# Attention on one core: a ring of three decay pieces loaded ahead of the copies, a ScalarE relu in place of VectorE's minimum, integer turns, and half of the log steps on VectorE

## The chip, the core and the metric

One core of a Trainium2 chip runs the whole program in one launch. Its engines are TensorE (PE, with its weight loads as PEld), VectorE (DVE), ScalarE (ACT), GpSimd (POOL) and SyncE (SP, which here only issues transfers); ACT and POOL issue transfers too. The metric is the device time of one execution in microseconds (us), the median of the runs; lower is better.

## The reference

The reference is an attention layer with a decaying complex state, followed by two mixture-of-experts layers. Only the first layer is touched:

```python
mag = np.sqrt(a_re * a_re + a_im * a_im)
scale = np.minimum(mag, 0.999) / (mag + 1e-06)
a_re_n, a_im_n = (a_re * scale, a_im * scale)
for t in range(S):                       # S = 768, B = 4, H = 8, D = 48
    new_re = ar * S_re - ai * S_im       # ar, ai: a_re_n, a_im_n at t
    new_im = ar * S_im + ai * S_re
    S_re, S_im = (new_re + k[t] v[t]^T, new_im)
    y[t] = q[t] @ S_re
```

Everything is float32. y then goes through the gate and the experts.

## The kernel before, in words

The loop over t is replaced by chunks of 128 positions. For each of the NC = 6 chunks the kernel needs, for each position and channel, the running product of the decays: its size (exp of a running sum of logarithms, the "levels") and its angle (the "phases", a running sum of arctangents). Queries and keys are multiplied by size, cosine and sine; then products of 96-row blocks on TensorE give the scores, the causal mask is applied, and rows and states follow.

**Layout.** A chunk is 128 partitions x 1536 columns, worked on in two halves g = 0, 1 of 768 columns. Wherever the text says "half", it is one of these.

**One chunk of decays, n, in order.** SP loads `are` and `aim` (`load_decays`, L256 to L261). ACT squares both (`squares`, L519 and L520, of a_im into the tile `t1`); POOL adds them (`magnitude`, L393; VectorE does so for the first two chunks). ACT takes the logarithm of a_re (L529) and of the squared size (`log_mags`, L536), then exponentials (`inverses`, L543 and L547) that give 1/a_re and 1/size, and a small correction logarithm (`corrections`, L554). VectorE takes min(half the logarithm, log 0.999) (`halves_`, L1202); POOL subtracts the correction from it (`log_steps`, L400; VectorE for chunk 0, L1248). VectorE makes the tangent (`tangents`, L1240, L1241, L1164), ACT the arctangent (`angles`, L563) and its division by 2 pi (L565). VectorE scans the angles (`phases`, L1178), rounds them to whole turns by adding and subtracting a large constant (L1181), subtracts the turns (L1184) and carries the last column over (L1186); the next half's scan waits for that. It scans the log steps (`levels`, L1193). ACT makes sines and cosines (`waves`, L573 to L578) and exponentials (`decays`, L588 into `ep`, L590 into `en`). VectorE multiplies everything (`products`, L1210, L1256, L1218). SP copies the products of cosines into the layout TensorE reads (`pack`, L282, 22 transfers for a chunk), POOL those of sines (L409, 22 transfers).

**What overlaps what.** The 24 steps s = 0 to 23 (four batches for each chunk) run scores (PE, L860, after `end_decays`, L836 to L841, in the first step of a chunk), masks (VectorE, L1272, two for each step), key copies (ACT, L611), outer products (L872), rows (L887, L893), the state's add (VectorE, L1292 or L1297) and update (L1305), the row copies (ACT L619, L627) and the logits (L1312). While steps of chunk n - 1 run, VectorE and ACT work on chunk n. Their orders are written out by hand: each engine has one stream of small units, and each step takes a fixed number of them (`fill`). VectorE's are 4 before the masks and 4 after the update in a chunk's first step, and so on, 24 for a chunk.

**SP's queue in order for chunk n:** 11 copies for half 0, 11 for half 1, then both halves of decays n + 2, then queries, keys and values of chunk n + 1. So the decays of chunk n + 2 stand behind the 22 copies of chunk n. ACT's squares of chunk n + 1 stand in its stream between the angles and the waves of chunk n.

## Time and profile before

| | us |
|---|---|
| median of three runs | 859.66 (857.15 to 862.06) |
| span of the profiled execution | 877.7 |
| intervals 1 to 5 | 40.1, 38.0, 39.6, 39.5, 39.9 |
| attention, until the routing begins on VectorE | 0 to 270.6 |
| routing and experts | the rest |

Interval n is the time from SP's first copy of chunk n - 1 to its first copy of chunk n; in it the decays of chunk n are made and the steps of chunk n - 1 run. The copies of chunk 0 begin at 35.1 us.

Of the profiled execution the span is the only time that is given; it is from its first to its last instruction. A row of a timeline is: start in us, duration in us, engine (with q: its queue of transfers), line, operation, output <- input and shapes, count; in brackets how long the engine had been idle before it, and what ended the idle time. An instruction's duration contains the time for which it was held up after it was issued.

### The profile page before, as it was taken

The numbers are of one execution on the slowest core, as the hardware profiler recorded it, in microseconds if no ns is written. First come the engines' busy times: TensorE is split into PE (matmuls) and PEld (weight loads), VectorE is DVE, ScalarE is ACT, GpSimd is POOL, SyncE is SP. The second block draws the span as 40 slices with busy tenths as digits, with TensorE's granted clock in tenths as the row PEclk, the third lists the DMA queues.
The fourth block names the chain that finished last, engine by engine and source line by source line (L and its number), as shares of the span: only waits on it lengthen the run. The fifth ranks groups of instructions, "written<-read, shape, count | busy, mean of one in ns | idle before, by whom it ended". The sixth has DMA issues, their size and how long they took to land.

```text
span 877.7 us, 15041 instructions
## 1 busy us (share of the span) xinstructions
PE 744.6 (85%) x5483; PEld 554.5 (63%) x5483; DVE 466.8 (53%) x1248; ACT 320.2 (36%) x589; POOL 216.0 (25%) x280
## 2 busy tenths in 40 slices
PE   0086988899984279999999999999869999999997
PEld 0075978888883245555565655566536788877885
DVE  6979999999945746555464646463303500000000
ACT  7889898987611011111112121112111222222221
POOL 0345564745251010201111111112612210000000
PEclk9999899888986569997999999999969999999999
DMA  8294966868451313222140505063332899988991
GB/s 284 61 275 99 274 154 219 189 214 215 118 138 28 116 57 111 89 75 97 33 166 28 171 28 171 28 243 127 124 104 80 307 362 372 322 310 301 326 325 59
DMA packets 93100, 149.24 MB, mean 170 GB/s; under 512 B 21781, under 2 KB 70577, under 8 KB 92272
## 3 DMA queue, kind: packets, MB, share of 16 engines
q1 hardware_dynamic: 65584, 116.12, 39.8%
q0 software_dynamic: 11328, 23.80, 9.4%
q10 hardware_dynamic: 16128, 8.52, 3.5%
q8 instruction: 37, 0.61, 0.3%
q14 instruction: 23, 0.19, 0.1%
HBM read 112.58 MB, written 19.93 MB: 151 GB/s over the span
## 4 chain that ended last, share of the span: by engine, by line
PE 64%; DVE 12%; issue 6%; DMA 5%; SPq 5%; ACT 5%; another core or an unknown queue 1%; POOL 1%; ACTq 0%; DVEq 0%; POOLq 0%
PE bank L975 15%; PE bank L988 14%; PE bank L1093 9%; PE bank L1102 9%; PE bank L927 6%; SPq L282 5%; DMA arena<-in_a_im 3%; PE bank L860 2%; PE bank L1012 2%; DMA arena<-sorted 2%; PE bank L964 1%; DVE arena L1178 1%; DMA arena<-arena 1%; PE bank L1001 1%; DVE arena L1193 1%
## 5 line engine op out<-in xcount | busy, mean ns | idle before, releaser
L975 PE MATMUL bank<-arena 128*128 128x384 f32 x384 | 145.7, 514 | 0.0
L988 PE MATMUL bank<-arena 128*128 128x384 f32 x384 | 142.1, 505 | 0.0
L860 PE MATMUL bank<-arena 96*128 96x224 f32 (+1 forms) x384 | 89.5, 397 | 16.6 <-ACT arena L611 9.6
L1093 PEld LDWEIGHTS bank<-arena 128*128 128x128 f32 x816 | 94.1, 192 | 5.4 <-ACT arena L767 0.9
L1093 PE MATMUL bank<-arena 128*128 128x128 f32 x816 | 94.7, 275 | 0.7 <-ACT arena L767 0.7
L1102 PE MATMUL bank<-arena 128*128 128x384 f32 x272 | 93.4, 486 | 0.0
L860 PEld LDWEIGHTS bank<-arena 96*128 96x128 f32 x384 | 79.9, 228 | 21.0 <-issue 14.7
L409 POOL DMA_DIRECT2D arena<-arena x129 | 72.0, 569 | 81.9 <-DVE arena L1218 76.5
L988 PEld LDWEIGHTS bank<-arena 128*128 128x128 f32 x384 | 69.1, 193 | 34.7
L975 PEld LDWEIGHTS bank<-arena 128*128 128x128 f32 x384 | 68.6, 194 | 35.1 <-issue 3.0
L1671 DVE SCALAR_TENSOR_TENSOR arena<-bank,arena 128x384 f32<-128x384 f32 x17 | 10.5, 616 | 148.9 <-PE bank L1102 148.9
L707 ACT ACTIVATE arena<-bank 128x384 f32<-128x384 f32 x64 | 31.4, 491 | 135.1 <-PE bank L975 132.2
L475 POOL DMA_INDIRECT arena<-rows,arena x24 | 24.9, 1038 | 221.8 <-DVE arena L1456 216.6
L767 ACT ACTIVATE arena<-bank 128x128 f32<-128x128 f32 x136 | 35.8, 277 | 83.2 <-PE bank L1093 82.4
L1102 PEld LDWEIGHTS bank<-arena 128*128 128x128 f32 x272 | 49.1, 190 | 27.0
L927 PEld LDWEIGHTS bank<-arena 128*15 128x15 bf16 x1344 | 37.4, 88 | 38.6 <-DVE arena L1474 31.5
L927 PE MATMUL bank<-arena 128*15 128x8 bf16 x1344 | 43.0, 167 | 15.9 <-DVE arena L1474 15.9
L497 POOL DMA_INDIRECT out<-arena x17 | 16.7, 984 | 160.1 <-DVEq L1675 139.2
L836 PE MATMUL bank<-arena,ends_sb 128*96 128x12 f32 x20 | 3.3, 276 | 57.0 <-DMA arena<-arena 57.0
L1481 DVE TENSOR_REDUCE arena<-bank 15x1 f32<-15x8 f32 x56 | 8.6, 154 | 77.1 <-PE bank L927 77.1
L700 ACT COPY arena<-bank 128x384 f32<-128x384 f32 x24 | 11.5, 479 | 99.4 <-PE bank L964 89.3
L1218 DVE TENSOR_TENSOR arena<-arena 128x768 f32<-128x768 f32 x48 | 43.8, 954 | 0.8
(266 smaller groups left out, 1160.9 us busy)
## 6 DMA issues: line engine op xcount, KB each, us to landing
arena<-in_moe_w SPq DMA_DIRECT2D x50, 1536.0 KB, 7.7
arena<-arena POOLq DMA_DIRECT2D x47, 144.0 KB, 3.6
arena<-arena SPq DMA_DIRECT2D x46, 144.0 KB, 3.7
arena<-in_v SPq DMA_DIRECT2D x6, 1024.0 KB, 10.0
arena<-in_a_re SPq DMA_DIRECT2D x12, 384.0 KB, 4.3
arena<-in_a_im SPq DMA_DIRECT2D x12, 384.0 KB, 4.9
arena<-in_q SPq DMA_DIRECT2D x12, 384.0 KB, 6.6
arena<-in_k SPq DMA_DIRECT2D x12, 384.0 KB, 7.4
```

The costliest lines, as they stand in the source:

```text
L282: sp.dma_start(dst, src).then_inc(ev(f"packed{g}"), 16)
L409: pool.dma_start(dst, src).then_inc(ev(f"sines_packed{g}"), 16)
L475: pool.indirect_dma_start(out=xe[p][:, t * DM:(t + 1) * DM], out_offset=None, in_=rows1, in_offset=bass.IndirectOffsetOnAxis(ap=toks_i[:, ...
L707: act.activation(hT[n % 2][:, f * CAP:(f + 1) * CAP], pP[f % 2][:, 0:CAP], ACT.Relu)\
L767: act.activation(hT[p][:, f * P:(f + 1) * P], slot_hidden[f % 4][:, 0:P], ACT.Relu).then_inc(ev("relu2"), 1)
L860: mm = pe.matmul(bank[i][:, to:to + width], keys[p][0:SD, j * KW + e * P:j * KW + (e + 1) * P], queries[p][0:SD, from_:from_ + width], sta ...
L927: mm = pe.matmul(search_bank[0:TH, counts_at:counts_at + E], cmp_[:, n * TH:(n + 1) * TH], co[:, n * E:(n + 1) * E], start=(n == 0), stop= ...
L975: mm = pe.matmul(pP[f % 2][:, 0:CAP], w1_sb[p][:, kt * FF + f * P:kt * FF + (f + 1) * P], xeT[p][:, kt * CAP:(kt + 1) * CAP], start=(kt == ...
L988: mm = pe.matmul((pY, pKV)[m % 2][:, 0:DM], hT[p][:, f * CAP + t * P:f * CAP + (t + 1) * P], w2_sb[p][:, f * DM:(f + 1) * DM], start=(f == ...
L1093: mm = pe.matmul(slot_hidden[f % 4][:, 0:P], w1_sb[p][:, kt * FF + f * P:kt * FF + (f + 1) * P], xeT[p][:, kt * P:(kt + 1) * P], start=(kt ...
L1102: mm = pe.matmul((pY, pKV)[p][:, 0:DM], hT[p][:, f * P:(f + 1) * P], w2_sb[p][:, f * DM:(f + 1) * DM], start=(f == 0), stop=(f == FT - 1))
L1218: dve.tensor_tensor(by_tile(dst, g), by_tile(src, g), in_run(cs, g) if wave is cs else by_tile(sn, g), ALU.mult)\
```

## The change: what it does

- **Ring.** `are` and `aim` each become a ring of three halves (`re_of`, `im_of`; the third slot is `spare`, in the place of `t1`). Half 0 of the decays of chunk n + 3 is loaded after the values of chunk n + 1. Half 1 of the decays of chunk n + 2 stays behind the copies of chunk n, now alone.
- **ScalarE.** `halves_` goes. In `inverses` ACT makes `relu(log 0.999 - half the logarithm)` into `t2`, and the correction is scaled so that the log step is the negative of the sum of both; the scan subtracts. The division of the angle by 2 pi (L565) goes. Table sets are named: one with both exp and ln for `inverses`, `corrections` and `decays`.
- **Turns.** VectorE multiplies the scanned angle by 1/(2 pi) into an int32 tile (`turns`, in the place of L1181), and `scalar_tensor_tensor` subtracts it.
- **Log steps.** POOL makes those of half 0 only. VectorE makes those of half 1 at the head of `phases(n)`, that is, after the masks, add and update of the chunk's first step.
- **The square of a_im** goes to `en` (to `keys[1]` for chunk 1). So `squares` also waits for older copies, and the second exponential of `decays(n)` waits for POOL's sum for chunk n + 1.
- **Order.** VectorE's stream has 22 units for a chunk, and the last step takes two fewer.

```diff
+cap_log = sb("cap_log", [P, 1], F32)
+cap_inverse = sb("cap_inverse", [P, 1], F32)
...
-are, aim, qn, kn, t1, mg, ep, en, sn = (at(W) for _ in range(9))
+are, aim, spare, qn, kn, mg, ep, en, sn = (at(W) for _ in range(9))
...
+turns = sn.bitcast(I32)
...
+def re_of(n, g):
+    return (half(are, 0), half(are, 1), half(spare, 0))[(2 * n + g) % 3]
+def im_of(n, g):
+    return (half(aim, 0), half(aim, 1), half(spare, 1))[(2 * n + g) % 3]
+def tiles_of(piece):
+    return piece.rearrange("p (j t) -> p j t", t=P)
...
+def im_squared(n):
+    return keys[1] if n == 1 else en
...
     def load_decays(n, g):
...
-        if n >= 1:
-            sp.wait_ge(ev("ratio_parts"), 2 * (2 * (n - 1) + g + 1))
-        sp.dma_start(half(are, g), a_re[n, :, cols]).then_inc(ev(f"decays_in{g}"), 16)
-        sp.dma_start(half(aim, g), a_im[n, :, cols]).then_inc(ev(f"decays_in{g}"), 16)
+        arrived = ev(f"decays_in{n % 2}{g}")
+        if 2 * n + g >= 3:
+            sp.wait_ge(ev("ratio_parts"), 2 * (2 * n + g - 2))
+        sp.dma_start(re_of(n, g), a_re[n, :, cols]).then_inc(arrived, 16)
+        sp.dma_start(im_of(n, g), a_im[n, :, cols]).then_inc(arrived, 16)
...
-                for one in range(2):
-                    load_decays(n + 2, one)
+                load_decays(n + 2, 1)
...
+    load_decays(2, 0)
...
+        if n + 3 < NC:
+            load_decays(n + 3, 0)
...
+    link(pool.memset(cap_log[:, :], LN_CAP))
+    link(pool.memset(cap_inverse[:, :], 1.0 / 0.999))
...
     def magnitude(n, g):
...
-        pool.tensor_tensor(half(mg, g), half(mg, g), half(t1, g), ALU.add).then_inc(ev("mag2"), 1)
+        pool.tensor_tensor(half(mg, g), half(mg, g), half(im_squared(n), g), ALU.add).then_inc(ev("mag2"), 1)
...
     def log_steps(n, g):
...
-        pool.wait_ge(ev("halved"), 2 * n + g + 1)
+        pool.wait_ge(ev("shortfall"), 2 * n + g + 1)
...
-        pool.tensor_tensor(in_run(t2, g), in_run(t2, g), by_tile(t1, g), ALU.subtract).then_inc(ev("log_steps"), 1)
+        pool.tensor_tensor(in_run(t2, g), in_run(t2, g), by_tile(mg, g), ALU.add).then_inc(ev(f"log_steps{g}"), 1)
...
-            for g in range(2):
-                log_steps(n + 1, g)
+            log_steps(n + 1, 0)
...
         for g in range(2):
-            act.wait_ge(ev(f"decays_in{g}"), 32 * (n + 1))
-            act.wait_ge(ev("halved"), 2 * (n - 1) + g + 1)
-            act.wait_ge(ev("log_steps"), 2 * (n - 1) + g + 1)
-            act.activation(half(mg, g), half(are, g), ACT.Square).then_inc(ev("squared"), 1)
-            act.activation(half(t1, g), half(aim, g), ACT.Square).then_inc(ev("squared"), 1)
+            act.wait_ge(ev(f"decays_in{n % 2}{g}"), 32 * (n // 2 + 1))
+            act.wait_ge(ev(f"log_steps{g}"), n)
+            if n >= 2:
+                act.wait_ge(ev(f"packed{g}"), PACKS * (n - 1))
+            act.activation(half(mg, g), re_of(n, g), ACT.Square).then_inc(ev("squared"), 1)
+            act.activation(half(im_squared(n), g), im_of(n, g), ACT.Square).then_inc(ev("squared"), 1)
...
     def log_res(n):
...
+        act.preload_act_table_set("natural_log")
         for g in range(2):
-            act.wait_ge(ev(f"decays_in{g}"), 32 * (n + 1))
+            act.wait_ge(ev(f"decays_in{n % 2}{g}"), 32 * (n // 2 + 1))
...
-            act.activation(in_run(t3, g), by_tile(are, g), ACT.Ln).then_inc(ev("log_re"), 1)
+            act.activation(in_run(t3, g), tiles_of(re_of(n, g)), ACT.Ln).then_inc(ev("log_re"), 1)
...
     def inverses(n):
...
+        act.preload_act_table_set("natural_log_exp_and_others")
...
-            act.activation(half(t1, g), half(mg, g), ACT.Exp, scale=-0.5).then_inc(ev("inverted"), 1)
+            if n == 0:
+                act.wait_ge(ev("runs_cleared"), 2)
+            act.activation(in_run(t2, g), by_tile(mg, g), ACT.Relu, scale=-0.5, bias=cap_log[:, 0:1])\
+               .then_inc(ev("shortfall"), 1)
+            act.activation(half(mg, g), half(mg, g), ACT.Exp, scale=-0.5).then_inc(ev("inverted"), 1)
...
-            act.activation(half(t1, g), half(t1, g), ACT.Ln, scale=1e-6, bias=1.0).then_inc(ev("corrections"), 1)
+            act.activation(half(mg, g), half(mg, g), ACT.Ln, scale=1e-6 / 0.999, bias=cap_inverse[:, 0:1]).then_inc(ev("corrections"), 1)
...
-            act.wait_ge(ev("angles"), 2 * n + g + 1)
-            act.activation(in_run(cs, g), in_run(cs, g), ACT.Copy, scale=1.0 / TWO_PI).then_inc(ev("in_turns"), 1)
...
     def decays(n):
...
+        act.preload_act_table_set("natural_log_exp_and_others")
...
+            if 1 <= n < NC - 1:
+                act.wait_ge(ev("mag2"), 2 * (n + 1) + g + 1)
...
     def phases(n):
...
+        if n >= 1:
+            log_steps(n, 1)
...
-            dve.wait_ge(ev("in_turns"), u + 1)
+            dve.wait_ge(ev("angles"), u + 1)
...
-            dve.tensor_scalar(by_tile(sn, g), in_run(t3, g), MAGIC, MAGIC, ALU.add, ALU.subtract).then_inc(ev("rounded"), 1)
+            dve.tensor_scalar(by_tile(turns, g), in_run(t3, g), 1.0 / TWO_PI, None, ALU.mult).then_inc(ev("rounded"), 1)
...
-            dve.tensor_tensor(in_run(t3, g), in_run(t3, g), by_tile(sn, g), ALU.subtract).then_inc(ev("reduced"), 1)
+            dve.scalar_tensor_tensor(in_run(t3, g), in_run(t3, g), 1.0 / TWO_PI, by_tile(turns, g), ALU.mult, ALU.subtract)\
+               .then_inc(ev("reduced"), 1)
...
-            dve.tensor_copy(by_run(cs, g)[:, :, 1], by_run(t3, g)[:, :, RUN - 1]).then_inc(ev("carried"), 1)
+            dve.tensor_scalar(by_run(cs, g)[:, :, 1], by_run(t3, g)[:, :, RUN - 1], TWO_PI, None, ALU.mult).then_inc(ev("carried"), 1)
...
         for g in range(2):
-            dve.wait_ge(ev("log_steps"), 2 * n + g + 1)
-            dve.tensor_tensor_scan(all_runs(t2, g), gate, all_runs(t2, g), 0.0, ALU.mult, ALU.add).then_inc(ev("levels"), 1)
-            yield
-    def halves_(n):
-        for g in range(2):
-            dve.wait_ge(ev("log_mag"), 2 * n + g + 1)
-            if n >= 1:
-                dve.wait_ge(ev("decayed"), 2 * (2 * (n - 1) + g + 1))
-            dve.tensor_scalar(in_run(t2, g), by_tile(mg, g), 0.5, LN_CAP, ALU.mult, ALU.min).then_inc(ev("halved"), 1)
+            dve.wait_ge(ev(f"log_steps{g}"), n + 1)
+            dve.tensor_tensor_scan(all_runs(t2, g), gate, all_runs(t2, g), 0.0, ALU.mult, ALU.subtract).then_inc(ev("levels"), 1)
...
-    def first_log_steps():
-        for g in range(2):
-            dve.wait_ge(ev("halved"), g + 1)
-            dve.wait_ge(ev("corrections"), g + 1)
-            dve.tensor_tensor(in_run(t2, g), in_run(t2, g), by_tile(t1, g), ALU.subtract).then_inc(ev("log_steps"), 1)
+        dve.tensor_tensor(by_tile(sn, g), tiles_of(re_of(n, g)), in_run(t3, g), ALU.mult).then_inc(ev("ratio_parts"), 1)
+        dve.tensor_tensor(in_run(cs, g), tiles_of(im_of(n, g)), in_run(t3, g), ALU.mult).then_inc(ev("ratio_parts"), 1)
+    def log_steps(n, g):
+        dve.wait_ge(ev("shortfall"), 2 * n + g + 1)
+        dve.wait_ge(ev("corrections"), 2 * n + g + 1)
+        dve.tensor_tensor(in_run(t2, g), in_run(t2, g), by_tile(mg, g), ALU.add).then_inc(ev(f"log_steps{g}"), 1)
...
     def scaled(n, g, a):
...
-        if n + 1 < NC:
-            yield from halves_(n + 1)
...
-    for stage in (tangents(0), halves_(0)):
-        for _ in stage:
-            pass
-    first_log_steps()
+    for _ in tangents(0):
+        pass
+    for g in range(2):
+        log_steps(0, g)
...
     def all_waves():
-        yield from halves_(1)
...
     for s in range(STEPS):
-        first, second, third = ((4, 0, 4), (0, 4, 2), (0, 2, 2), (0, 4, 2))[s % B]
-        if s == 0:
-            fill(2)
+        first, second, third = ((4, 0, 4), (0, 4, 2), (0, 2, 2), (0, 4, 0))[s % B]
```

## Rows read from the trace of the kernel before

**Rows 1.** Windows, intervals 3 to 5: length; PE, PEld, DVE, ACT, POOL; clock, DMA, GB/s.

```profile
113.20:152.80 39.60, 34.32 (x300) 32.07 (x299) 38.54 (x54) 34.79 (x50) 22.62 (x26) 0.91 0.71 207
152.80:192.30 39.50, 34.36 (x301) 32.36 (x301) 37.23 (x54) 35.12 (x50) 22.63 (x26) 0.91 0.73 207
192.30:232.20 39.90, 36.71 (x307) 34.87 (x307) 38.47 (x54) 33.33 (x47) 15.48 (x24) 0.87 0.63 166
```

**Rows 2.** Timeline of SP, the copies of two chunks.

```profile
113.19 19.10 SPq L282 DMA_DIRECT2D arena<-arena  x22
...
152.81 19.32 SPq L282 DMA_DIRECT2D arena<-arena  x22
```

**Rows 3.** Timeline of ACT while the decays of chunk 3 are made.

```profile
120.98 1.58 ACT L543 ACTIVATE arena<-arena 128x768 f32<-128x768 f32 x2
...
136.71 0.84 ACT L519 ACTIVATE arena<-arena 128x768 f32<-128x768 f32 x1 [1.58 <-DMA arena<-in_a_im]
...
140.31 0.84 ACT L519 ACTIVATE arena<-arena 128x768 f32<-128x768 f32 x1 [2.02 <-DMA arena<-in_a_im]
...
152.67 0.84 ACT L590 ACTIVATE arena<-arena 128x768 f32<-128x768 f32 x1
```

**Rows 4.** Timeline of DVE in the same interval.

```profile
124.98 1.19 DVE L1202 TENSOR_SCALAR arena<-arena 128x768 f32<-128x768 f32 x2
...
131.75 1.27 DVE L1272 TENSOR_TENSOR arena<-bank,ucum 128x512 f32<-128x512 f32 x2
...
133.53 2.02 DVE L1305 TENSOR_TENSOR arena<-arena 96x384 f32<-96x384 f32 x1
...
144.37 0.56 DVE L1305 TENSOR_TENSOR arena<-arena 96x384 f32<-96x384 f32 x1
144.85 3.44 DVE L1193 TENSOR_TENSOR_SCAN arena<-arena 128x780 f32<-128x780 bf16 x2
...
150.59 0.16 DVE L1210 COPY arena<-arena 128x6 f32<-128x6 f32 x1 [0.54 <-ACT arena L588]
```

**Rows 5.** Timeline of POOL in the same interval.

```profile
131.82 3.31 POOL L400 TENSOR_TENSOR arena<-arena 128x768 f32<-128x768 f32 x2 [3.28 <-DVE arena L1164]
...
144.58 5.33 POOL L393 TENSOR_TENSOR arena<-arena 128x768 f32<-128x768 f32 x1 [3.58 <-DVE arena L1186]
```

**Rows 6.** Timeline of DVE, the first steps of chunks 0, 1 and 3 (intervals 1, 2, 4).

```profile
56.44 0.69 DVE L1272 TENSOR_TENSOR arena<-bank,ucum 128x512 f32<-128x512 f32 x1 [2.20 <-PE bank L860]
...
94.62 0.69 DVE L1272 TENSOR_TENSOR arena<-bank,ucum 128x512 f32<-128x512 f32 x1 [0.76 <-PE bank L860]
...
96.14 2.08 DVE L1178 TENSOR_TENSOR_SCAN arena<-arena 128x780 f32<-128x780 bf16 x1 [0.23 <-DVE arena L1292]
...
173.47 0.69 DVE L1272 TENSOR_TENSOR arena<-bank,ucum 128x512 f32<-128x512 f32 x1 [1.38 <-PE bank L860]
```

**Rows 7.** Timeline of PE, the first scores of chunks 2 and 3.

```profile
126.64 4.88 PE L860 MATMUL bank<-arena 96*128 96x224 f32 x16
...
165.94 0.82 PE L836 MATMUL bank<-arena,ends_sb 128*96 128x12 f32 x4 [2.91 <-DMA arena<-arena]
...
167.88 5.55 PE L860 MATMUL bank<-arena 96*128 96x224 f32 x16
```

**Rows 8.** Window of PE, in the first scores of chunk 3: length, busy, clock, DMA, GB/s.

```profile
169.00:172.00 3.00, 3.00 (x9) 0.50 0.71 160
```

**Rows 9.** Timeline of ACT, chunk 0.

```profile
10.62 1.28 ACT L543 ACT_TABLE_LOAD   x1
...
20.03 0.84 ACT L565 ACTIVATE arena<-arena 128x768 f32<-128x768 f32 x1
```

**Rows 10.** Timeline of DVE, chunk 0.

```profile
18.25 1.02 DVE L1202 TENSOR_SCALAR arena<-arena 128x768 f32<-128x768 f32 x2
19.19 1.82 DVE L1248 TENSOR_TENSOR arena<-arena 128x768 f32<-128x768 f32 x2
```

**Rows 11.** DVE by line and form: count, busy us, mean ns, idle before.

```profile
L1181 DVE TENSOR_SCALAR arena<-arena 128x768 f32<-128x768 f32 x12 | 6.7, 560 | 0.4
```

More of the change, by code:

```diff
@@ L641, in _ @@
             for g in range(2):
-                act.wait_ge(ev(f"decays_in{g}"), 32)
-                act.activation(half(t1, g), half(aim, g), ACT.Square).then_inc(ev("first_im_squared"), 1)
-                act.activation(in_run(t3, g), by_tile(are, g), ACT.Ln).then_inc(ev("log_re"), 1)
+                act.wait_ge(ev(f"decays_in0{g}"), 32)
+                act.activation(half(im_squared(0), g), im_of(0, g), ACT.Square).then_inc(ev("first_im_squared"), 1)
+                act.activation(in_run(t3, g), tiles_of(re_of(0, g)), ACT.Ln).then_inc(ev("log_re"), 1)
             for stage in (log_mags(0), inverses(0), corrections(0), angles(0), squares(1), waves(0), decays(0),
@@ L1224, in first_magnitudes @@
                 for g in range(2):
-                    dve.wait_ge(ev(f"decays_in{g}"), 32)
-                    dve.tensor_tensor(half(mg, g), half(are, g), half(are, g), ALU.mult).then_inc(ev("first_re_squared"), 1)
+                    dve.wait_ge(ev(f"decays_in0{g}"), 32)
+                    dve.tensor_tensor(half(mg, g), re_of(0, g), re_of(0, g), ALU.mult).then_inc(ev("first_re_squared"), 1)
                     dve.wait_ge(ev("first_re_squared"), g + 1)
                     dve.wait_ge(ev("first_im_squared"), g + 1)
-                    dve.tensor_tensor(half(mg, g), half(mg, g), half(t1, g), ALU.add).then_inc(ev("mag2"), 1)
+                    dve.tensor_tensor(half(mg, g), half(mg, g), half(im_squared(0), g), ALU.add).then_inc(ev("mag2"), 1)
             def second_magnitudes():
```

4 lines of the change are left out of this document (1 added, 3 removed).

## The prediction, made before the changed kernel ran

> **What bounds the kernel now.** I first read the windows by interval. VectorE is busy 37.2 to 38.5 us of each interval of 39.5 to 39.9 us; ScalarE has 33 to 35 us, TensorE 34 to 37 [rows 1]. So VectorE sets the pace, and the question is what holds it in the rest. The chain of waits says something else: it runs through SP's copies and the decays behind them. Its links are there: SP issues copies for 19.1 us, then the decays; ScalarE's squares wait 1.58 us for the first half and 2.02 us for the second [rows 2, 3]. But what VectorE itself loses to that is the 0.54 us before its first product [rows 4]. The chain follows whatever ended last, by however little; the idle column says what a cure is worth.
>
> So I went through VectorE's timeline of one interval. There are three losses. The state's update takes 2.02 us at 133.53 and 0.56 us at 144.37, in the same shape: 1.46 us too much [rows 4]. At 133.53 GpSimd is in its two log steps, 131.82 to 135.13, and the update ends 0.4 us behind them [rows 5]. The second loss is the mask of a chunk's first step, which in some intervals waits for scores: 2.20, 0.76 and 1.38 us [rows 6]. The scores themselves wait for the copies of half 0, and TensorE then runs them slowly: 4.88 us at 126.64, 5.55 us at 167.88 [rows 7], where the granted clock is 0.50, its lower level of 1.2 GHz [rows 8]. The third loss is the 0.54 us.
>
> So three circles of nearly one length, 38 to 40 us, run through an interval: VectorE's own work; copies, decays, squares, waves, products, copies; and copies of half 0, scores, mask, phases, levels, products, copies. A gain counts only as far as the other two let it.
>
> **The change part by part.**
>
> *Ring.* Half 0 of the decays is now there a chunk early. Half 1 takes the place in SP's queue that half 0 had, so its squares should start near 136.71 in place of 140.31, 3.6 us sooner [rows 3]. VectorE can use 0.54 us of that [rows 4]. Since half 1 is still behind the copies, this circle stays; by the same rows it is near 36 us, shorter than the other two. The loads past which steps are moved are the same in number. The new wait of the squares for older copies is for the transfers issued just ahead of that load, so it ends with it: nothing.
>
> *The minimum.* It leaves VectorE: two instructions, 1.19 us a chunk [rows 4]. They stood between the products and the tangents, so the mask of the next step can come that much sooner, if its scores are there. In interval 3 they are: the scores end at 126.64 + 4.88 = 131.5, the second mask starts at about 132.4 [rows 4, 7], so 0.85 of the 1.19 us counts. In intervals 1, 2 and 4 VectorE already waits there [rows 6], and the gain goes into a longer wait. In interval 5 I take all of it.
>
> On ScalarE two relus come at the price of the other activations, 0.84 us [rows 3], perhaps 0.1 us more for a bias column; two divisions by 2 pi (0.84 us each) and one table load of five (1.28 us) go [rows 9]. That is nothing or a gain, and it is hidden: ScalarE works 35 us of an interval of 39.6 [rows 1]. The Trainium skill (ScalarE: Activation LUTs, Rules for kernel authors) speaks against this part: relu, max and min belong on VectorE, which needs less time for them. On the durations the trace agrees with it, 0.6 against 0.84 us. By that rule the sum would hold a loss here (rival E) and by the rows it holds a gain, since the dearer engine has 4 us to spare and the cheaper one hardly any [rows 1].
>
> *Log steps of half 1.* On VectorE one costs 1.82 / 2 = 0.91 us [rows 10]. It stands behind the first step's masks, on the third circle, so nothing hides it: +0.91 us in each of five intervals. GpSimd's one remaining step ends near 131.8 + 1.7 = 133.5, before the update [rows 5], so the 1.46 us should go in intervals 3 and 5. In interval 2 the 0.36 us by which the scan at 96.14 is long (2.08 us against 3.44 / 2 for each of two scans of the same form [rows 4]) and its 0.23 us of idle time should go [rows 6]. In interval 4 the masks come so late that GpSimd held nothing up.
>
> *Turns.* The rounding took 0.56 us [rows 11]. No row has a multiplication into int32 of this size. Its bounds are 0.56 us, as for the same form into float32, and 0.91 us, the pace of two-input instructions of that size [rows 10]. I take 0.56, the nearest form; the other end adds 0.35 us twelve times, 4.2 us. The subtraction with a multiplication is taken at the price of the old one: nothing.
>
> *The second exponential* now waits for GpSimd's sum, which ends at 144.58 + 5.33 = 149.9; it starts at 152.67, or 151 if ScalarE comes 1.6 us sooner [rows 3, 5]. Covered by about 1 us; below as a rival. *Constants* on GpSimd: two small fills before anything waits for it, nothing.
>
> **The sum.** *Start:* the minimum (1.02 us) and one table load (1.28 us) go before the first scan, two relus (1.7 us) come into ScalarE's chain, and the first scan no longer waits for the division that ends at 20.87 [rows 9, 10]. The scan starts at about 20.5: -0.4 us (bounds -0.9 and 0). *Interval 1:* the mask waits anyway, then the log step: +0.9. *Interval 2:* +0.91 - 0.36 - 0.23 = +0.3. *Interval 3:* -0.85 - 1.46 - 0.54 + 0.91 = -1.9. *Interval 4:* if the scores come as late as before, +0.91 less the idle time before the products, taken as 0.54 like interval 3's, +0.4; if they come as in interval 3, where they ended 18.3 us after the first copy and the second mask did not have to wait until 20.7 [rows 2, 6, 7], 2.3 us less, -1.9. I take the middle, -0.7. *Interval 5:* -1.19 - 1.46 + 0.91 = -1.7. All: -3.5 us, with bounds of -1.9 and -5.2 by the scores and the start.
>
> Routing and experts are only shifted. The trace's span is 877.7 us, 18 above the median of the runs, and nearly all of attention is within its first 271 us; I carry the difference over to the median as it is: 859.7 - 3.5 = **856.2 us**, between 854.5 and 857.8.
>
> **The rivals.**
>
> *A. The scores keep up* (faster). If TensorE, now waiting less, runs the first scores at the higher clock level, VectorE alone is the bound. Then intervals 2 to 5 lose the minimum (1.19) and their idle and blocked time (0.5 to 1.8) and pay 0.91: about -1.3, -2.3, -2.0, -1.9; with the first interval's +0.5, -7 us: 852.7. For it: in interval 5 no mask waits. Against it: three intervals show the slow scores.
>
> *B. The integer rounding runs at the slower pace:* +4.2 us, 860.4. For it: the output is another type and no row shows it. The Trainium skill (VectorE: DVE Perf Modes, What auto-detection actually checks) lists no condition on a 4-byte type for the fast two-port mode, which would leave 0.56 us; no run here shows that yet.
>
> *C. The squares still start late.* If the second half's decays land as late as the second pair did (140.31) and not as the first (136.71) [rows 3], the circle through them stays at 39.6 us. Intervals 3 to 5 gain nothing: -0.4 + 0.9 + 0.3 = +0.8, 860.5. For it: the transfer still stands behind 22 copies. Against it: it has the earlier place.
>
> *D. ScalarE stands at the new wait* (slower). GpSimd's sum took 5.33 us because it got no turn while VectorE scanned until 148.2; it got one under the masks that follow [rows 4, 5]. If it misses those, which it does once it is asked more than about 1.5 us later, it must pass the products, and ScalarE stands in front of its second exponential until about 158.5 in place of 151. Then the reciprocals for the next tangents come 7.5 us late. They ended at 122.6, and the tangents could begin once the minimum was done at 126.2 [rows 3, 4]: 3.6 us are slack, 3.9 us are lost in each of intervals 2 to 4, +11.7 - 3.5 = +8, near 868. Against it: GpSimd is asked by the same carry, which keeps its place before the scan.
>
> *E. ScalarE becomes the bound.* Then nothing that VectorE saves counts, and the minimum costs 0.84 us in place of 0.6, twice in each of five chunks: +2.4 us, 862. Against it: ScalarE's 35 us of 39.6 [rows 1].
>
> **How the numbers follow.** Chances: the sum 0.45, A 0.23, B 0.12, C 0.09, D 0.08, E 0.03. 0.5% is 4.3 us, about what a measurement can tell from no change here (the three runs spread over 4.9). Faster by more than that needs below 855.4: most of A and 0.3 of the sum's own range, 0.36. Slower needs above 864: D and the upper tails of B and E, 0.12. The rest, 0.52, lies within. The range runs from 850.5, which takes in most of A, to 862.5, which takes in B, C and E, and leaves out D and the lowest part of A; the sum's own range is 853 to 859.
>
> **What the profile after would show.** Right: no update longer than 0.6 us in the first step; the integer rounding at 0.56 us; squares of half 0 without a wait; VectorE's idle time gathered before the second mask of a first step; intervals near 41, 38.3, 37.7, 38.8 and 38.2 us. Wrong: a rounding of 0.9 us (B); squares of half 1 waiting beyond 140 us (C); an exponential waiting for GpSimd (D); first scores in 3.3 us (A). The sum is most in danger from TensorE's clock in the first steps, which no edit touches and every edit shifts.

## The result, and the profile after

The changed kernel takes 847.87 us (median of six runs, 843.96 to 853.37) against 858.50 for the kernel before on the same chip (six runs, 853.99 to 862.06). The medians are 10.6 us apart; the ratio of the runs is 0.9895, with a 95% interval of 0.9864 to 0.9927, which makes it 9.0 us less (6.3 to 11.7). The prediction was 856.2 with a range down to 850.5: the direction was right, and the 3.5 us that it forecast are less than half of what was measured. The profiled execution after took 851.33 us (span 849.6), so it is one of the longer ones. Some runs of the kernels below took over 1.5% longer than the fastest of the same kernel; the table of the experiments gives medians with and without them.

Windows of the profile after, intervals 3 to 5 (length; PE, PEld, DVE, ACT, POOL; clock, DMA, GB/s), against [rows 1]:

```profile
112.94:151.17 38.23, 32.38 (x296) 30.29 (x295) 36.86 (x53) 33.15 (x48) 20.94 (x25) 0.94 0.73 214
151.17:191.09 39.92, 38.36 (x310) 36.30 (x309) 36.99 (x53) 35.03 (x50) 20.97 (x25) 0.84 0.66 185
191.09:228.26 37.17, 32.84 (x302) 30.99 (x301) 36.65 (x53) 31.06 (x45) 13.81 (x23) 0.95 0.65 178
```

VectorE's busy time falls by 1.7 us in interval 3 and by 1.8 in interval 5, and in interval 5 VectorE has no wait of 0.3 us or more left. Timeline of VectorE after, interval 3, against [rows 4]:

```profile
130.40 1.27 DVE L1290 TENSOR_TENSOR arena<-bank,ucum 128x512 f32<-128x512 f32 x2
131.59 0.54 DVE L1315 TENSOR_TENSOR arena<-bank,arena 96x384 f32<-96x384 f32 x1
132.17 0.56 DVE L1323 TENSOR_TENSOR arena<-arena 96x384 f32<-96x384 f32 x1
132.65 0.95 DVE L1268 TENSOR_TENSOR arena<-arena 128x768 f32<-128x768 f32 x1
...
135.32 0.56 DVE L1210 TENSOR_SCALAR arena<-arena 128x768 int32<-128x768 f32 x1
...
148.95 0.16 DVE L1231 COPY arena<-arena 128x6 f32<-128x6 f32 x1 [0.85 <-ACT arena L613]
```

The update is back at 0.56 us (2.02 before), the log step costs 0.95, the integer turns 0.56. The wait before the products has not gone: 0.85 us for 0.54. ScalarE's and GpSimd's timelines after show why, against [rows 3] and [rows 5]:

```profile
133.75 0.84 ACT L539 ACTIVATE arena<-arena 128x768 f32<-128x768 f32 x1 [0.67 <-ACT x_rows L654]
...
138.67 0.84 ACT L539 ACTIVATE arena<-arena 128x768 f32<-128x768 f32 x1 [3.34 <-DMA arena<-in_a_im]
```

```profile
130.47 1.68 POOL L420 TENSOR_TENSOR arena<-arena 128x768 f32<-128x768 f32 x1 [2.19 <-DVE arena L1191]
137.22 1.81 POOL L413 TENSOR_TENSOR arena<-arena 128x768 f32<-128x768 f32 x1 [5.08 <-DVE arena L1216]
142.62 5.33 POOL L413 TENSOR_TENSOR arena<-arena 128x768 f32<-128x768 f32 x1 [3.58 <-DVE arena L1216]
```

The squares of half 0 no longer wait for data; those of half 1 start 25.7 us after the first copy of the chunk, against 27.1 before. GpSimd's sums stand where they stood.

Interval 4 is long for another reason. VectorE waits there for scores and outer products of later steps while TensorE's granted clock is at its lower level (1.2 GHz), behind a stretch in which it was busy for 1.33 of 3 us:

```profile
156.48 0.69 DVE L1290 TENSOR_TENSOR arena<-bank,ucum 128x512 f32<-128x512 f32 x1 [0.60 <-PE bank L887]
...
158.98 0.55 DVE L1315 TENSOR_TENSOR arena<-bank,arena 96x384 f32<-96x384 f32 x1 [1.81 <-PE bank L899]
```

```profile
147.00:150.00 3.00, 1.33 (x14) 1.00 0.23 66
150.00:153.00 3.00, 2.84 (x8) 0.53 0.08 16
153.00:156.00 3.00, 3.00 (x10) 0.50 0.75 152
```

(The first fence is VectorE's timeline, the second PE's windows: length, busy, clock, DMA, GB/s.) Such a loss of some 2.4 us occurs in traces of both kernels, in interval 4 or 5, in some executions. An interval with it is called disturbed below.

### The profile page after: what moved, and what is told of

It reads as the page before. It is cut to its first block, busy times and chain, and to the rows that moved or that the text cites. A ratio compares the mean times of both kernels' runs of the same rounds, so it can differ in the third digit from the quotient of the medians.

```text
span 849.6 us, 15017 instructions
## 1 busy us (share of the span) xinstructions
PE 738.9 (87%) x5483; PEld 551.8 (65%) x5483; DVE 461.8 (54%) x1241; ACT 312.7 (37%) x583; POOL 207.3 (24%) x277
## 4 chain that ended last, share of the span: by engine, by line
PE 65%; DVE 13%; DMA 6%; ACT 5%; issue 4%; SPq 4%; ACTq 1%; POOLq 0%; DVEq 0%; POOL 0%
PE bank L1002 16%; PE bank L1015 14%; PE bank L1120 9%; PE bank L1129 9%; PE bank L954 4%; SPq L298 4%; PE bank L887 4%; DMA arena<-in_a_im 2%; DMA arena<-sorted 2%; DVE arena L1207 2%; PE bank L1039 2%; DMA arena<-arena 2%; PE bank L991 1%; DVE arena L1213 1%; PE bank L1028 1%
## 5 line engine op out<-in xcount | busy, mean ns | idle before, releaser
L1002 PE MATMUL bank<-arena 128*128 128x384 f32 x384 | 144.0, 510 | 0.0
L1015 PE MATMUL bank<-arena 128*128 128x384 f32 x384 | 139.9, 499 | 0.0
L887 PE MATMUL bank<-arena 96*128 96x224 f32 (+1 forms) x384 | 87.6, 390 | 17.0 <-DVE arena L1290 7.2
L1129 PE MATMUL bank<-arena 128*128 128x384 f32 x272 | 93.4, 487 | 0.0
L887 PEld LDWEIGHTS bank<-arena 96*128 96x128 f32 x384 | 77.7, 221 | 21.6 <-issue 15.6
L794 ACT ACTIVATE arena<-bank 128x128 f32<-128x128 f32 x136 | 35.7, 277 | 82.8 <-PE bank L1120 82.8
```

The lines of the kernel that those rows point to most:

```text
L794: act.activation(hT[p][:, f * P:(f + 1) * P], slot_hidden[f % 4][:, 0:P], ACT.Relu).then_inc(ev("relu2"), 1)
L887: mm = pe.matmul(bank[i][:, to:to + width], keys[p][0:SD, j * KW + e * P:j * KW + (e + 1) * P], queries[p][0:SD, from_:from_ + width], sta ...
L1002: mm = pe.matmul(pP[f % 2][:, 0:CAP], w1_sb[p][:, kt * FF + f * P:kt * FF + (f + 1) * P], xeT[p][:, kt * CAP:(kt + 1) * CAP], start=(kt == ...
L1015: mm = pe.matmul((pY, pKV)[m % 2][:, 0:DM], hT[p][:, f * CAP + t * P:f * CAP + (t + 1) * P], w2_sb[p][:, f * DM:(f + 1) * DM], start=(f == ...
L1129: mm = pe.matmul((pY, pKV)[p][:, 0:DM], hT[p][:, f * P:(f + 1) * P], w2_sb[p][:, f * DM:(f + 1) * DM], start=(f == 0), stop=(f == FT - 1))
```

## The experiments

Most were made on **attention alone**: a kernel that ends with the logits of the last chunk and leaves out the routing and the experts. They all have five or six runs, on five chips, on which the whole kernel before had medians of 856.1 to 857.4 us.

| attention alone | median us of all runs (range) | without those over 1.5% above the fastest | the latter, to the changed one |
|---|---|---|---|
| before | 278.16 (277.47 to 281.03) | 278.16 | +9.5 |
| changed | 269.37 (268.03 to 275.06) | 268.71 | |
| changed, without the ring | 276.99 (274.12 to 279.24) | 276.26 | +7.5 |
| changed, the minimum back | 274.58 (272.08 to 275.06) | 274.58 | +5.9 |
| changed, log steps back | 270.13 (268.95 to 270.89) | 270.13 | +1.4 |
| mainly the ring | 277.26 (275.66 to 278.61) | 277.26 | +8.6 |
| before, idle matmuls | 278.13 (274.99 to 281.09) | 276.74 | +8.0 |
| changed, waves first | 271.94 (269.13 to 272.20) | 271.94 | +3.2 |
| changed, idle matmuls at the start | 270.33 (268.65 to 270.82) | 270.33 | +1.6 |
| changed, GpSimd's sum late | 278.95 (275.73 to 280.18) | 278.66 | +10.0 |
| changed, no ring, sum out of the way | 277.21 (275.65 to 278.01) | 277.21 | +8.5 |

The expectations go by the medians of all runs, 269.4 for the changed one; the text behind them goes by the last column.

**Where the 9 us are.** The first two kernels and the two whole ones once more.

> The kernel before, ending after attention: routing and both expert layers are left out, and the rows of attention go to the output. In the traces, routing began at 270.6 us before and at 265.5 us after, so theory 1 (attention alone saved some 5 us, and the other 5 us of the 10.6 between the medians lie behind it, in code that was not edited) expects about 273 us here and 5 us less in the cut of the changed kernel. Theory 2 (attention saved all 10.6 us, and the trace of before happens to show a fast attention) expects about 278 us here, some 10 us more than the changed cut.

> The changed kernel, ending after attention: routing and both expert layers are left out. Theory 1: about 268 us, 5 us less than the same cut of before. Theory 2: about 268 us, but 10 us less than the cut of before. The sum of the prediction, 3.5 us, would be 1.5 us too small in its own stretch by theory 1 and 7 us by theory 2.

> The kernel before, unchanged, for a second trace. Its first trace spans 877.7 us, 18 us over the median of its runs, and holds two stalls of 6.7 and 8.8 us among the experts that follow nothing shown. Theory 1: attention ends near 270.6 us again and the part behind it, 607 us in the first trace, comes out near 586 us, which is still 2 to 6 us more than the 584 us of the changed kernel. Theory 2: attention ends near 276 us, and the part behind it takes the same 582 us as in the changed kernel.

> The changed kernel, unchanged, for a second trace: how much attention (265.5 us in the first) and the part behind it (584.1 us) vary from one execution to the next. Theory 1: attention within 1 us, the part behind it by several us. Theory 2: both within 1 or 2 us.

Attention alone saves 9.5 us (8.8 by the medians of all runs), as much as the whole kernel; routing and experts are out of it, as theory 2 had it. The traced executions show less of it: routing begins at 270.6 and 271.7 us before (not at 276) and at 265.5 and 265.8 us after, where interval 4 is long (39.92 and 39.25 us). The whole kernels gave 855.74 (before, median of twelve runs) and 849.74 (after, a single run).

**Without the ring.** Both halves of the decays go behind the copies again.

```diff
-                        load_decays(n + 2, 1)
+                        for one in range(2):
+                            load_decays(n + 2, one)
...
-            load_decays(2, 0)
...
-                if n + 3 < NC:
-                    load_decays(n + 3, 0)
```

> The changed kernel, attention alone, with both halves of the decays behind the copies again, as before the change; the three slots stay. Theory R (the ring pays): the squares of half 0 wait again and those of half 1 end about 1.7 us later than the 138.67 + 1.7 of the trace after, so VectorE waits 1.7 us longer before its products in intervals 2 to 4: +3.4 to +5.1, 272.8 to 274.5. Theory N (VectorE's idle time before the products is 0.5 us before and 0.6 to 0.85 after, so the ring has bought nothing that counts): within 0.8 us of 269.4.

+7.5 us, more than either theory gave: the ring pays, and most of all. Its timelines of ScalarE, VectorE and GpSimd, interval 3 (of the longest of its five runs):

```profile
139.86 0.84 ACT L539 ACTIVATE arena<-arena 128x768 f32<-128x768 f32 x1 [5.14 <-DMA arena<-in_a_im]
...
142.41 0.84 ACT L539 ACTIVATE arena<-arena 128x768 f32<-128x768 f32 x1 [0.97 <-DMA arena<-in_a_im]
```

```profile
142.21 1.99 DVE L1212 TENSOR_SCALAR arena<-arena 128x768 int32<-128x768 f32 x1
...
152.68 0.16 DVE L1233 COPY arena<-arena 128x6 f32<-128x6 f32 x1 [0.39 <-ACT arena L613]
```

```profile
141.51 2.27 POOL L412 TENSOR_TENSOR arena<-arena 128x768 f32<-128x768 f32 x1 [7.73 <-ACT arena L540]
```

Two things show. The interval is 40.3 us again, with the squares of half 1 coming 27.8 us after the first copy (114.59). And the rounding, 0.56 us elsewhere, takes 1.99: GpSimd's sum of half 0, which waits for those squares, now falls on it. The last two experiments take these apart.

**The minimum back.** VectorE gets two multiplications by 1.0 of the minimum's form at its old place.

```diff
+            def halves_(n):
+                for g in range(2):
+                    dve.wait_ge(ev("shortfall"), 2 * n + g + 1)
+                    dve.tensor_scalar(in_run(t2, g), in_run(t2, g), 1.0, None, ALU.mult).then_inc(ev("halved"), 1)
+                    yield
...
+                if n + 1 < NC:
+                    yield from halves_(n + 1)
```

> The changed kernel, attention alone (the routing and the experts are left out, as in the cut kernels), with two VectorE instructions of the minimum's form put back at their old place between the products and the tangents; they multiply by 1.0. Price alone: 1.19 us a chunk, 1.02 in chunk 0. Theory W (VectorE's own work is all that counts, in every interval): +7.0 us over the changed cut's 269.4, 276.4. Theory P (the prediction's step: where the mask waits for scores anyway the minimum costs nothing; intervals 3 and 5 alone pay, 0.85 and 1.19, and the start 1.0): +3.0, 272.4. Theory T (the later tangents and masks also bring TensorE's slow first scores back): more than +7, with d12 matmuls at 0.8 us in most chunks.

+5.9 (5.2 by the medians of all runs) of the 7.0 us that the instructions take. Theory P, the prediction's own step, gave 3.0: the minimum counts in more intervals than it allowed. In the trace, interval 4 is 38.36 us long, 1.04 more than the 37.32 of the undisturbed execution shown below, and no first mask waits in it; that step had put this at nothing.

**The log steps back on GpSimd.**

```diff
-                if n >= 1:
-                    log_steps(n, 1)
...
-                    log_steps(n + 1, 0)
+                    for g in range(2):
+                        log_steps(n + 1, g)
```

> The changed kernel, attention alone, with the second half's log steps back on GpSimd. By rows: VectorE saves 0.95 us in each of five intervals, and the update of the first step, 0.56 us at 132.17 of the trace after, is held again until GpSimd's second step is done, 1.46 us in the intervals in which the masks don't wait. Theory W: (1.46 - 0.95) x 4 or 5 = +2.0 to +2.6, 271.4 to 272.0. Theory P (the masks wait in three intervals, so the update is held up in two only): 2 x 0.51 - 3 x 0.95 = -1.8, 267.6. Theory T (a held update makes the next scores of TensorE late as well, and the clock falls): over +3.

+1.4 us, with ratios to the whole kernel whose intervals overlap (0.3152, 0.3141 to 0.3162, against 0.3140, 0.3126 to 0.3154): no difference that can be told. The trace has the trade: the update of intervals 3 and 4 takes 2.03 us again, and VectorE has one log step less.

**Mainly the ring.** The last two edits together, so that VectorE's and GpSimd's work is as before and the decays come early.

> The changed kernel, attention alone, with VectorE given back the minimum's two instructions and GpSimd both halves' log steps, so that of the change mainly the ring is left (the integer turns and the relus stay too). Undoing single parts of the changed cut (269.4) has cost 7.6 us for the ring, 5.2 for the minimum and 0.7 for the log steps, 13.5 together, where the whole change is worth 8.8. Theory C (two circles of nearly one length, VectorE's and that of the decays through the copies; the longer one decides): with VectorE's circle as long as before, intervals 3 and 4 are its own 37.2 + 1.19 - 0.95 us plus 1.66 us in which the update and a scan are held up, 39.1, against 39.6 before: 275 to 278, so the ring alone gains little. Theory R (the ring is what pays by itself): 278.2 - 7.6 = 270.6.

277.26: the ring alone is worth 0.9 us, which can't be told from nothing (ratios to the whole kernel 0.3238, 0.3224 to 0.3251, against 0.3250, 0.3234 to 0.3267), and all the rest without the ring 1.9. Together they are worth 9.5. Theory C holds: neither part pays much by itself.

**Idle matmuls before the first scores,** in the kernel before.

```diff
+                if b == 0 and s > 0:
+                    pe.wait_ge(ev("masked"), 2 * (s - 1) + 1)
+                    pe.wait_ge(ev("keys_turned"), min(2 * (s - 1) + 1, 2 * (STEPS - B)))
+                    for _ in range(16):
+                        pe.matmul(bank[1][:, 224:288], ident[:, :], ident[:, 0:64], start=True, stop=True)
```

> The kernel before, attention alone, with 16 idle matmuls (128x128 by 64 columns, into columns that nothing reads) on TensorE ahead of the first scores of chunks 1 to 5, in the time in which it otherwise waits for the copies. Theory T (the slow first scores, at granted clock 0.50 after a pause of 2 to 4 us, are what the change got rid of): the end-decay matmuls take 0.51 us in place of 0.8, the first scores 3.3 in place of 4.9, the masks wait less, 0.3 to 1.4 us in each of three or four chunks: -2 to -4 us from 278.2, 274 to 276. Theory W (VectorE's own work decides): within 0.8 us of 278.2, or slower if the idle matmuls delay the work behind them.

In chunks 1, 3 and 4 the scores behave as theory T wants: the first scores take 3.27 us, and no first mask waits for them. In chunk 2 they do not. PE and VectorE of that kernel (the longest of its six runs), chunk 2:

```profile
124.48 3.79 PE L855 MATMUL bank<-ident 128*128 128x64 f32 x32
...
129.84 6.25 PE L868 MATMUL bank<-arena 96*128 96x224 f32 x16
```

```profile
136.12 0.69 DVE L1281 TENSOR_TENSOR arena<-bank,ucum 128x512 f32<-128x512 f32 x1 [2.13 <-PE bank L868]
```

The time does not move by more than the runs scatter: 278.13 for 278.16 by all runs, 276.74 without the two longest, with ratios to the whole kernel whose intervals overlap (0.3232, 0.3217 to 0.3247, against 0.3250, 0.3234 to 0.3267). PE, chunk 1, and VectorE at the end of the same interval:

```profile
85.02 3.79 PE L855 MATMUL bank<-ident 128*128 128x64 f32 x32
88.64 0.46 PE L839 MATMUL bank<-arena,ends_sb 128*96 128x12 f32 x4
...
89.63 3.27 PE L868 MATMUL bank<-arena 96*128 96x224 f32 x16
```

```profile
112.12 0.16 DVE L1219 COPY arena<-arena 128x6 f32<-128x6 f32 x1 [0.78 <-ACT arena L590]
```

The interval is 40.3 us, and VectorE waits for ScalarE's exponentials at its end; the squares of half 1 came 27.8 us after its first copy (101.84). Interval 4, too, is 39.3 us long without a wait of its first mask. So in the kernel before the slow scores are not what holds the pace, and theory T falls. What scores that come sooner are worth once the decays come sooner as well, this run can't show.

**Waves first.** In ScalarE's stream the waves of half 0 go before the squares of half 1.

```diff
-                yield from squares(n + 1) if n + 1 < NC else (None, None)
-                yield from waves(n)
+                one, other = squares(n + 1) if n + 1 < NC else iter((None, None)), waves(n)
+                for stage, units in ((one, 1), (other, 3), (one, 1)):
+                    for _ in range(units):
+                        next(stage)
+                        yield
+                yield from other
...
-((2, 0, 0, 0), (2, 3, 5, 0), ...
+((2, 0, 0, 0), (4, 1, 5, 0), ...
```

> The changed kernel, attention alone, with ScalarE's stream in another order: the waves of half 0 before the squares of half 1, which stood idle for 3.34 us at 138.67 for their data. By the trace after the squares then start at 140.2, when the data are there, the second waves at 142.8 in place of 144.2, and the exponential that VectorE waits for comes 1.3 us sooner: VectorE's idle 0.6 to 0.85 us before the products goes in intervals 2 to 4. Theory C (VectorE alone is the bound once the decays' circle is shorter): -1.5 to -2.5 us from 269.4, 267 to 268. Theory N (something else ends as late): within 0.7 us of 269.4.

Not faster (271.94). The wait before the products is gone in all intervals, as meant, but in intervals 2 and 3 of this execution the second mask waits 2.20 and 0.95 us for scores: the third circle stands right behind the second.

**Idle matmuls at the start.** 24 of them before the first scores of chunk 0.

```diff
+                    pe.wait_ge(ev("products"), 1)
+                    for _ in range(24):
+                        pe.matmul(bank[1][:, 224:288], ident[:, :], ident[:, 0:64], start=True, stop=True)
```

> The changed kernel, attention alone, with 24 idle matmuls (128x128 by 64 columns) on TensorE between the first copy of chunk 0 and the first scores, which it otherwise waits for from 0 to 47.5 us. There the first two batches' scores take 8.4 us for 32 matmuls records at the lower clock level, and the second mask waits 1.1 to 1.6 us for them. Theory T (the clock there costs time): scores in 5.4 to 6.6 us, the mask's wait gone, -1 to -1.6 us, 268. Theory N: the idle matmuls change nothing in the clock, or VectorE waits for the copies' end all the same: within 0.7 us of 269.4.

No gain (270.33); the scores there took 9.46 us. My naming of the lower level in this expectation was wrong: the granted clock in that stretch reads 1.00. From interval 2 on this execution had no disturbance, and its intervals 3 to 5 show what those of the changed kernel come to. Windows, columns as above:

```profile
113.33:150.63 37.30, 32.81 (x302) 31.00 (x301) 36.78 (x53) 34.27 (x49) 21.00 (x25) 0.95 0.75 219
150.63:187.95 37.32, 32.80 (x302) 30.98 (x301) 36.80 (x53) 34.27 (x49) 20.99 (x25) 0.95 0.70 198
187.95:225.11 37.16, 31.14 (x302) 29.61 (x301) 36.64 (x53) 31.06 (x45) 13.84 (x23) 1.00 0.64 178
```

VectorE has no wait of 0.3 us or more here. The squares of half 1 start here 23.1 us after the first copy (136.45): the load of this half lands at different times from execution to execution, 23 to 26 us.

**The collision alone.** In the changed kernel GpSimd's sum of half 0 waits until VectorE has made its second scan.

```diff
             def magnitude(n, g):
+                pool.wait_ge(ev("scanned"), 2 * n)
```

> The changed kernel, attention alone, with one more wait on GpSimd: its sum of the squares of half 0 starts only when VectorE has done the second scan, as it happened in the run without the ring, where the sum came to stand beside VectorE's integer rounding (142.21, 1.99 us in place of 0.56). The decays, squares and waves come as early as in the changed cut. Question: how much of the 7.6 us that the ring is worth is this collision alone. Theory K (the collision): the rounding takes 1.99 us in intervals 1 to 4, 1.43 us each, +4.3 to +5.7 from 269.4, 273.7 to 275.1. Theory L (the lateness of decays, squares and waves is what costs, and the held rounding lies beside it): the rounding is held as well, but the time rises by less than 1.5 us, below 271.

+10.0 us: as much as the whole change is worth, from one sum that starts 27.7 us after the first copy and not 24.3 (142.72 - 115.04, 137.22 - 112.94). VectorE and GpSimd of this kernel, interval 3:

```profile
142.67 0.56 DVE L1215 TENSOR_SCALAR arena<-arena 128x768 int32<-128x768 f32 x1
143.26 2.46 DVE L1218 SCALAR_TENSOR_TENSOR arena<-arena 128x768 f32<-128x768 f32 x1
```

```profile
142.72 2.19 POOL L415 TENSOR_TENSOR arena<-arena 128x768 f32<-128x768 f32 x1 [8.48 <-DVE arena L1212]
```

Here it is the subtraction behind the rounding that is held, 2.46 us for 0.96: 1.5 us in each of four intervals, 6.0 together. The profiled execution (276.17) is near that; the other runs reach 280, and what they lose beyond it no trace shows.

**Without the ring, the sum out of the way.** On top of the edit that takes the ring away, both sums wait for the second carry, which puts them beside the scans of the levels.

```diff
-                pool.wait_ge(ev("carried"), 2 * (n - 1) + g + 1)
+                pool.wait_ge(ev("carried"), 2 * n)
```

> The changed kernel, attention alone, without the ring (both halves of the decays behind the copies, 277.0 as it stands), and with GpSimd's sum of the squares of half 0 waiting for VectorE's second carry, so that it stands beside the scans of the levels and no longer beside the integer rounding and its subtraction. Theory K (without the ring it is the collision that costs: a rounding of 1.99 us in each of intervals 2 to 4, worth 1.43 us each by itself): at least 4.3 us of the 7.6 come back, 270 to 272.7. Theory L (the decays' circle through the copies is 40 us long of itself, because ScalarE's squares, waves and exponentials come late): the rounding is back at 0.56 us, VectorE waits as much longer before its products or for key copies, and the time stays at 275.5 to 278.5.

277.21, theory L. VectorE and ScalarE of this kernel, interval 3:

```profile
142.30 0.56 DVE L1212 TENSOR_SCALAR arena<-arena 128x768 int32<-128x768 f32 x1
...
152.71 0.16 DVE L1233 COPY arena<-arena 128x6 f32<-128x6 f32 x1 [1.32 <-ACT arena L613]
```

```profile
142.43 0.84 ACT L539 ACTIVATE arena<-arena 128x768 f32<-128x768 f32 x1 [0.95 <-DMA arena<-in_a_im]
```

The rounding is back at 0.56 us, VectorE gets to its products sooner and waits there longer; they start at 152.7 as in the run with the collision (152.68). So without the ring the late decays set the 40.3 us, and the held rounding lies beside them. In the changed kernel, where VectorE is the bound, such a collision costs about its full price (interval 3 is 38.64 us with the late sum, 37.30 undisturbed), and by the runs more.

## Why the prediction was wrong

**The scores** are the step that failed: "In intervals 1, 2 and 4 VectorE already waits there [rows 6], and the gain goes into a longer wait." The sum took the first masks' waits for scores as given, so that in these intervals the minimum counted nothing and the log step in full. In the runs the scores kept up. Predicted were +0.9, +0.3 and -0.7 us; means over three traces of each kernel went from 39.6 to 39.6, 38.5 to 37.8 and 39.5 to 38.7: +0.1, -0.7, -0.8. (The traces are the two whole kernels and the cut one; left out as disturbed are interval 4 of the second trace before and of the first after, and interval 5 of the first before and of the cut kernel after.) From the trace of before to the undisturbed one after, attention alone, interval 4 changes by -2.1. The waits did not grow but shrank: in interval 1 they were 2.20 us in each trace before and 1.62, 2.12 and 1.12 us after; in intervals 2 to 5 the first step's masks waited in 7 of 12 cases before and in 2 of 12 after (in 12 of 44 over all traces of the changed kernel and its variants). The first scores ended 19.6 us after the first copy before and 17.6 us after it in the changed kernel (means of ten undisturbed intervals): they began 1.1 us sooner and ran for 4.5 us in place of 5.4. PE and VectorE of the undisturbed execution, interval 4, against [rows 7] and [rows 6]; its first copy is at 150.63:

```profile
163.68 4.96 PE L893 MATMUL bank<-arena 96*128 96x224 f32 x16
```

```profile
168.11 1.27 DVE L1297 TENSOR_TENSOR arena<-bank,ucum 128x512 f32<-128x512 f32 x2
```

So the minimum was worth what VectorE pays for it in interval 4 as well; undoing it costs 5.9 us, where this step allowed 3.0. Interval 2 is another matter: in the undisturbed execution its mask still waits 1.16 us (1.15 in the cut kernel before). What is gone there is the wait of 0.76 us before the products, for which the sum had no term, since its trace did not show it in this interval. Why the scores come sooner stays open. The end-decay matmuls ran in 0.51 or 0.52 us in 7 cases before and in 11 after, behind pauses of TensorE of 1.1 to 4.2 us before and of at most 2.7 us after. No single edit is shown to do it; in the two runs without the ring such a mask waits in 2 of 8 cases.

**The circle through the decays.** "VectorE can use 0.54 us of that" is the price of curing this circle alone, and not what the ring is worth in the finished kernel. The trace of before had the circle's length: from the first copy (113.19) to the squares of half 1 (140.31) 27.1 us, to the first product (150.59) 10.3, to the next first copy (152.81) 2.2, together 39.6. The latter two legs are 10.3 and 2.2 us in the first three rows of this table; only the landing moves:

| | to the squares of half 1 | interval |
|---|---|---|
| before, interval 3 | 27.1 | 39.6 |
| changed, without the ring | 27.8 | 40.3 |
| changed, profiled | 25.7 | 38.2 |
| changed, undisturbed | 23.1 | 37.3 (VectorE's own) |

This circle set the pace before: in the three traces, each of the eight undisturbed intervals 2 to 4 ends 12.5 to 12.7 us behind the squares of half 1, whether its mask waits for scores or not. VectorE's circle had nearly the same length, so each hid the other, and the idle time showed only the difference, 0.54 us. That is what the runs give: 0.9 us for the ring alone (intervals 3 and 4 of that run are 38.97 us with VectorE hardly idle, so this is its own circle as it was), 1.9 for the rest alone, 9.5 for both. The sum had this right for interval 3: it let the decays' circle fall to about 36 us and then counted VectorE's gains in full. The prediction's rule, that a gain counts only as far as the other circles let it, it applied to the scores' circle as that stood before.

**Intervals 3 and 5** were nearly right: -1.9 and -1.7 predicted, -1.4 (39.65 to 38.20) and -1.7 (38.90 to 37.17) measured in the same way. Interval 3 keeps 0.85 us of idle time because half 1 landed at 138.67, 25.7 us after the first copy, between my estimate (23.5 us after it, 136.71) and rival C's (27.1, 140.31); in the undisturbed execution the 3.6 us came in full.

**The log steps and the update** came as priced: 0.95 for 0.91, the held update gone. Their net, +1.0 us in the sum, is nothing that can be told from zero. **The start** was -0.4 by the sum; the first copies come at 35.3 us (mean of three traces) against 35.7. The sum's own range stands twice in the prediction, as 854.5 to 857.8 and as 853 to 859; the measured time is below both.

**Rival A** gave the nearest time (852.7) and the right end state, VectorE alone as the bound. From the trace of before to the undisturbed one after, attention alone, the intervals change by +0.9, -0.9, -2.3, -2.1 and -1.8; A had +0.5, -1.3, -2.3, -2.0 and -1.9. With 1.1 us at the start and 0.4 at the end that is 7.7 of the 9.5 us (the undisturbed one is the kernel with idle matmuls at the start). The scores kept up, as A said; the reason that A gave, the higher clock level, shows only in part. First scores took 3.27 us in 5 of 12 cases after and in 2 of 12 before, but in the undisturbed execution those of intervals 3 and 4 took 4.77 and 4.96 us and were in time, because they had begun sooner. **B** is out: 0.56 us in all twelve roundings. **C** happened in part. **D** never showed: the sums ended before ScalarE asked. Yet GpSimd's sum was the dangerous neighbour, on VectorE's side: the run with that sum late gives back the whole gain. **E** is out, ScalarE is busy for 31 to 35 us of an interval.

Open: the means over traces add up to -5.0 us with the start, the undisturbed pair to -7.7, the medians to -9.5; the profiled executions of the changed kernel, 851.33 and 849.74, are longer than its median, and what the shorter ones gain beyond the undisturbed one no trace shows. Open too is the excess of the late sum over its 6.0 us.

## What to carry to other kernels

Where two circles of waits have nearly the same length, the idle time between them prices only a cure of one; add up each circle leg by leg from the trace, and price the edits against the length that all the others will have. A wait that the old trace shows need not be there in the new one, so do not let it swallow a gain without a row that says it stays. An edit that makes one engine faster moves its instructions against those of a neighbour that shares a resource with it, so look at what will then run beside them. A part that is worth nothing alone can be worth most of the gain beside the others, so test parts by taking them out of the finished change, not only by adding them to the old kernel.

## What the runs showed of the hardware that was not expected

- **GpSimd's sum and VectorE hold each other up by form.** Beside a sum or difference of two tiles on GpSimd, VectorE's one-input rounding took 1.99 us for 0.56, its two-input subtraction 2.46 for 0.96, its update 2.02 for 0.56; the masks, whose first input is in a bank of PSUM, took the same 1.27 us beside a sum that took 1.81, its shortest. The Trainium skill (SBUF — State Buffer, Who interferes with whom) says that a VectorE instruction contends with GpSimd if it runs in a two-port mode, and with GpSimd's reads if it has two inputs in SBUF, and that whichever issues first has the shared ports for the whole instruction; these rows agree.
- **A conversion to int32** of 128x768 costs the same 0.56 us as the float32 form. The Trainium skill (VectorE: DVE Perf Modes, What auto-detection actually checks) lists no condition against it, and the trace agrees.
- **Idle matmuls did not always keep TensorE fast.** In the run with idle matmuls before the first scores, 16 of them ran for 3.79 us. In chunks 1, 3 and 4 the first scores behind them took 3.27 us; in chunk 2 they took 6.25, and the granted clock was 1.00 during the idle matmuls and 0.59 in the 3.6 us behind them. At the start the opposite: the granted clock read 1.00, yet 24 idle matmuls took 10.47 us, and the scores behind them 9.46 us for 32 records, where 16 take 3.27 later. The granted clock of a window does not always tell how fast matmuls run.

```profile
128.40:132.00 3.60, 3.58 (x18) 0.59 0.96 235
```

```profile
35.08 10.47 PE L879 MATMUL bank<-ident 128*128 128x64 f32 x48 [35.08 <-DVE arena L1246]
...
49.40 9.46 PE L893 MATMUL bank<-arena 96*128 96x224 f32 x32
```

(The first fence is a window of PE in chunk 2 before the change: length, busy, clock, DMA, GB/s; the second is PE's timeline at the start of the changed kernel with idle matmuls there.)
